# Another order for normalisation, weight casts and the split of q and k in a fused attention and MLP kernel

### Which function is being tuned?

```python
scores = scale * np.matmul(q, k.transpose(0, 1, 3, 2))       # 4 x 8 heads x 576 x 576, head size 64
scores = np.where(masks, scores, -1e9)                       # 32 keys back, or 128 back at every 4th
attn = np.exp(scores - max); attn = attn / (sum + 1e-9)
x = (attn @ v) as 2304 x 512
h = x @ w_in; g = np.maximum(0.01 * h, h); x = g @ w_out     # 512 x 2048, 2048 x 512
a = x @ w1; b = x @ w2; h = a * b @ w3; return h @ w_out     # 512 x 1024 twice, 1024 x 1024, 1024 x 512
```

### What was edited?

VectorE's normalisation of a group, which stood behind the casts and low parts of its slot, stands first in the same slot. The casts of the weights that VectorE made in the slots of a and b (16 of 56 per batch) are made by ACT in the same slots, ahead of its exponentials, and counted on a semaphore of their own, which GpSimd waits for where it needs them. For q and k of the next batch the load is asked for two slots sooner, and ACT's cast and GpSimd's low parts are placed five slots ahead of the scores and not three; in GpSimd's slot the low part of the weights goes ahead of those of q, k and v.

```diff
--- before.py
+++ after.py
@@ -98,6 +98,16 @@
 
 REST_X_AT = {6 + SLOTS * b: [b] for b in range(B - 1)}
 REST_X_AT[SLOTS * (B - 1) - 2] = [B - 1]
+
+
+def rounded_by_act(n):
+
+    return n >= LEAD and SLOT_AB <= (n - LEAD) % SLOTS < SLOT_Y
+
+
+def rounded(n):
+
+    return sum(rounded_by_act(m) == rounded_by_act(n) for m in range(n + 1))
 
 
 def groups_at(step, n):
@@ -215,6 +225,7 @@
         qk_landed = [sem(f"qk_landed{i}") for i in range(ATTN_RAW)]
         v_landed = [sem(f"v_landed{i}") for i in range(ATTN_RAW)]
         stored = [sem(f"stored{i}") for i in range(TMP)]
+        w_hi_by_act = sem("w_hi_by_act")
         w_hi_made, w_lo_made, block_used = sem("w_hi_made"), sem("w_lo_made"), sem("block_used")
         consts, late_consts = sem("consts"), sem("late_consts")
         qk_hi_made, q_lo_made, k_lo_made = sem("qk_hi_made"), sem("q_lo_made"), sem("k_lo_made")
@@ -330,9 +341,10 @@
             def load_slots():
 
                 for n in range(B * SLOTS):
-                    for b, g in groups_at(0, n):
-                        load_qk(b, g)
-                        load_v(b, g)
+                    for group in groups_at(0, n + 2):
+                        load_qk(*group)
+                    for group in groups_at(0, n):
+                        load_v(*group)
                     if n + LOAD_LEAD >= B * SLOTS:
                         continue
                     if n + LOAD_LEAD == SLOT_Y:
@@ -393,7 +405,7 @@
 
             def low_ring(count, slot, raw_slot):
 
-                pool.wait_ge(w_hi_made, count)
+                pool.wait_ge(w_hi_by_act if rounded_by_act(count - 1) else w_hi_made, rounded(count - 1))
                 pool.tensor_tensor(w_lo[:, slot, :], w_raw[:, raw_slot, :], w_hi[:, slot, :].bitcast(F32),
                                    ALU.subtract).then_inc(w_lo_made, 1)
 
@@ -428,13 +440,13 @@
                     low_ring(splits(0, s), s % RING, s % RAW)
 
             for n in range(B * SLOTS):
-                for group in groups_at(0, n + 3):
+                if n + LEAD < B * SLOTS:
+                    low_ring(n + LEAD + 1, (n + LEAD) % RING, (n + LEAD) % RAW)
+                for group in groups_at(0, n + 5):
                     low_k(*group)
                     low_q(*group)
                 for group in groups_at(0, n - 2):
                     low_v(*group)
-                if n + LEAD < B * SLOTS:
-                    low_ring(n + LEAD + 1, (n + LEAD) % RING, (n + LEAD) % RAW)
 
         def x_pieces(x, e, g):
 
@@ -582,6 +594,8 @@
             for n in range(B * SLOTS + 2):
                 b, stage, i = ended_at(n - 1) or (None, None, None)
                 b2, stage2, i2 = ended_at(n - 2) or (None, None, None)
+                for group in groups_at(0, n - 1):
+                    normalise(*group)
                 if stage == "x1":
                     low_x1(b, i)
                     if b == B - 1:
@@ -598,12 +612,10 @@
                     mask_and_max(*group)
                 for group in groups_at(1, n):
                     low_pt(*group)
-                if n + LEAD < B * SLOTS:
+                if n + LEAD < B * SLOTS and not rounded_by_act(n + LEAD):
                     high_ring(n + LEAD)
                 for group in groups_at(2, n):
                     low_x(*group)
-                for group in groups_at(0, n - 1):
-                    normalise(*group)
                 if stage2 == "h":
                     low_g(b2, i2)
                     if b2 == B - 1:
@@ -622,6 +634,12 @@
         def _(act):
             def copy(dst, src):
                 return act.activation(dst, src, ACT.Copy)
+
+            def high_ring(n):
+
+                act.wait_ge(w_landed[n % RAW], 16 * ((PRE_BLOCKS + n) // RAW + 1))
+                act.wait_ge(block_used, PRE_BLOCKS + n - RING + 1)
+                copy(w_hi[:, n % RING, :], w_raw[:, n % RAW, :]).then_inc(w_hi_by_act, 1)
 
             def high_qk(b, g):
                 t = g % 2
@@ -788,9 +806,11 @@
                     high_c(b, i)
                     if b == B - 1:
                         rest_high_c(i)
+                if n + LEAD < B * SLOTS and rounded_by_act(n + LEAD):
+                    high_ring(n + LEAD)
                 for group in groups_at(0, n):
                     exp(*group)
-                for group in groups_at(0, n + 3):
+                for group in groups_at(0, n + 5):
                     high_qk(*group)
                 for group in groups_at(0, n - 1):
                     high_v(*group)
```

### What did one profiled run look like?

One profiled execution on the slowest core, in us unless ns is written; L12 is line 12 of the kernel. 1 busy time (PEld: TensorE's weight loads), 2 busy tenths in 40 slices (PEclk: granted clock), 3 DMA queues, 4 the chain that ended last, 5 costly groups with the idle time before them and its releaser, 6 DMA issues.

```text
span 844.4 us, 12098 instructions
## 1 busy us (share of the span) xinstructions
PE 827.8 (98%) x4160; PEld 677.6 (80%) x4160; DVE 538.5 (64%) x964; ACT 349.5 (41%) x969; POOL 480.3 (57%) x384
## 2 busy tenths in 40 slices
PE   7999999999999999999999999999999999999998
PEld 3555887888888878888888788888888888888887
DVE  2888578768963687788735877798378831145620
ACT  3785445455632454456424444555244400022211
POOL 5654666767764658777746777777433443233310
PEclk9999999999999999999999999999999999999999
DMA  9872653554343444445344444543522222212001
GB/s 235 245 205 83 200 151 105 151 151 133 102 138 113 141 127 129 139 136 139 109 127 125 128 135 138 151 128 100 150 63 63 63 71 68 63 50 76 1 19 57
DMA packets 59004, 99.36 MB, mean 118 GB/s; under 512 B 8768, under 2 KB 19008, under 8 KB 58944
## 3 DMA queue, kind: packets, MB, share of 16 engines
q1 hardware_dynamic: 54528, 93.87, 40.1%
q10 hardware_dynamic: 4416, 4.72, 1.6%
HBM read 91.75 MB, written 6.82 MB: 117 GB/s over the span
## 4 chain that ended last, share of the span: by engine, by line
PE 84%; DVE 9%; ACT 3%; issue 2%; POOL 1%; DMA 1%; SPq 0%; ACTq 0%; DVEq 0%; POOLq 0%
PE unit_ps L886 64%; PE score_ps L909 5%; PE unit_ps L848 3%; PE o_ps L835 3%; PE o_ps L909 2%; PE turn_ps L909 2%; PE score_ps L814 2%; ACT probs L645 2%; PE turn_ps L822 2%; DVE probs L482 1%; DVE stats L485 1%; DVE probs L479 1%; DVE probs L494 1%; DVE stats L490 1%; ACT qk_hi L624 1%
## 5 line engine op out<-in xcount | busy, mean ns | idle before, releaser
L397 POOL TENSOR_TENSOR w_lo<-w_raw,w_hi 128x512 fp32r<-128x512 f32 x224 | 322.9, 1452 | 213.1 <-DVE w_hi L465 201.9
L886 PE MATMUL unit_ps<-x_hi,w_hi 128*128 128x512 f32 x512 | 200.9, 392 | 0.0
L886 PE MATMUL unit_ps<-x_lo,w_hi 128*128 128x512 f32 x512 | 200.2, 391 | 0.0
L886 PE MATMUL unit_ps<-x_hi,w_lo 128*128 128x512 f32 x512 | 199.4, 389 | 0.0
L886 PE MATMUL unit_ps<-g_hi,w_hi 128*128 128x512 f32 x384 | 151.5, 395 | 0.0
L886 PE MATMUL unit_ps<-g_lo,w_hi 128*128 128x512 f32 x384 | 150.5, 392 | 0.0
L886 PE MATMUL unit_ps<-g_hi,w_lo 128*128 128x512 f32 x384 | 149.6, 390 | 0.0
L465 DVE CAST w_hi<-w_raw 128x512 fp32r<-128x512 f32 x218 | 115.2, 542 | 36.7 <-PE unit_ps L886 14.0
L415 POOL TENSOR_TENSOR qk_hi<-qk_raw,qk_hi 128x448 fp32r<-128x448 f32 x48 | 60.3, 1257 | 111.0 <-ACT qk_hi L624 111.0
L886 PEld LDWEIGHTS unit_ps<-x_hi,w_lo 128*128 128x128 f32 x512 | 96.2, 188 | 20.7
L886 PEld LDWEIGHTS unit_ps<-x_hi,w_hi 128*128 128x128 f32 x512 | 96.3, 188 | 18.5 <-issue 0.2
(11 more groups left out here) (105 smaller groups left out, 1234.2 us busy)
## 6 DMA issues: line engine op xcount, KB each, us to landing
w_raw<-w SPq DMA_DIRECT2D x80, 256.0 KB, 2.8
qk_raw<-attn_qk SPq DMA_DIRECT2D x96, 208.0 KB, 4.0
w_raw<-w_in SPq DMA_DIRECT2D x64, 256.0 KB, 2.7
w_raw<-w_out SPq DMA_DIRECT2D x64, 256.0 KB, 2.6
w_raw<-w_c SPq DMA_DIRECT2D x32, 256.0 KB, 2.6
v_raw<-attn_v SPq DMA_DIRECT2D x48, 128.0 KB, 3.7
out_t<-tmp ACTq DMA_DIRECT2D x16, 256.0 KB, 3.1
m_raw<-w_last SPq DMA_DIRECT2D x8, 256.0 KB, 8.0
```

The costliest lines, as they stand in the source:

```text
L397: pool.tensor_tensor(w_lo[:, slot, :], w_raw[:, raw_slot, :], w_hi[:, slot, :].bitcast(F32), ALU.subtract).then_inc(w_lo_made, 1)
L886: last = pe.matmul(unit_ps[u % BANKS][:], w[:, s % RING, cols], m[:, k0 + k, 0:MAIN], start=first and k == 0 and n == 0, stop=final and k ...
```

### What were the times without the change?

| what | value |
|---|---|
| median of 3 runs | 848.05 us (847.38 to 848.09) |
| the profiled execution's own time | 846.32 us |
| its span | 844.4 us |
| TensorE (PE) busy | 827.8 us, 98% |
| VectorE (DVE) busy | 538.5 us, 64% |
| ScalarE (ACT) busy | 349.5 us, 41% |
| GpSimd (POOL) busy | 480.3 us, 57% |
| granted TensorE clock, mean | 1.0 of full |

### What was predicted before the run?

TensorE was taken to bound the kernel, busy 827.8 of 844.4 us. Removing 5.4 us of its idle time from 848.05 gives 842.65; with a little left, 842.9 us was expected, 841.9 to 845.0 in 8 of 10 cases.

### Faster or slower?

The edit hardly moved the run time (+0.45%).

The changed kernel took 850.93 us (849.2 to 852.85, 6 runs) against 847.3 us (846.48 to 848.09, 6 runs) before: a ratio of 1.0045, 95% interval 1.0035 to 1.0056. It is slower by 0.45%, where 0.6% faster was forecast.

What follows compares the result with a forecast made beforehand.

Steps and rivals of the forecast that it cites:

- the waits that were to go: In the first three batches' slots, after the next batch's attention begins: the turning's and scores' waits idle TensorE, 5.4 us together.
- 0.7 us at the longest: The scores' longest wait for GpSimd's low part of q, as the prediction read it.
- The sum: The forecast total: 848.05 - 5.4 = 842.65 us if all the idle time goes, with a little left for a rest.
- the turning's wait: TensorE's turning of the probabilities waits for VectorE's normalisation, 1.6 us at the longest; normalising first should remove it entirely.
- the other side: VectorE, held until ACT's exponentials end, delays later work: 15 us of new waits, about 858 us; slower given 0.04.
- Its other half: In that slower case, ACT's added casts help make a new wait of 1 us or more in many slots.
- bring nothing directly: Casts moved to ACT, 16 of 56 per batch, leave VectorE in slots where TensorE does not wait: no direct gain.
- q and k two slots sooner: Splitting q and k 24 matmuls sooner, near 5 us, far more than the 0.7 us the scores waited.
- The scores' wait: TensorE's scores wait for GpSimd's low part of q, put at 0.7 us at the longest.

### Why was the prediction wrong?

**The main cause.** The change put VectorE's normalisation, which must wait for ACT's exponentials, ahead of everything else in its slot, and so ahead of the multiplication a*b. ACT makes the high part of that product next, and idled for it: 35.1 us in the loop (90 to 604 us) against 4.4 before. Behind it ACT's high part of x came late, VectorE stood up to 3.74 us at the instruction that needs it, and TensorE then waited up to 2.3 us for the low part of the turned probabilities. With the multiplication alone put back ahead of the normalisation, and all else of the change kept, the kernel took 839.35 us in place of 850.93: this one order was worth 11.6 us and turned a gain of 0.99% into a loss of 0.45%.

**Right: the waits that were to go went.** TensorE's idle time of 1.8 us in each of three batches, from the turning that waited for the normalisation and the scores that waited for the low part of q, is gone: the three stretches of 30 us are busy for 30.00 us. The 5.4 us forecast for them is what the trace shows. That the scores waited "0.7 us at the longest" was read from the part before the loop; in the loop it was 0.2 us at a time. The sum, taken from the idle time, does not change by it.

**Half right: what removes the turning's wait.** The prediction gave it to the normalisation's new place. With the normalisation left where it was, and ACT's casts and the earlier q and k kept, the kernel took 841.87 us and 3.3 of the 4.7 us of that wait went all the same. In the second batch the normalisation began 0.8 us sooner after the exponentials, with ACT's cast of q and k out of the way, and its first operation took 0.16 us and not 0.99.

**Wrong, and the step that failed: the sum had no term for new waits.** The prediction worked out that the normalisation, put first in its slot, would end ahead of TensorE's need, and subtracted the 5.4 us. That was worked out in a slot of h and carried to all slots. What it steps over differs by slot: at the start of the attention a leaky maximum that itself waits for ACT, in the slots of a and b the multiplication that ACT waits for. There 8.24 us of idle time stand after the change where nothing stood before.

**Wrong: the chance of the other side.** The way to a slower kernel was named rightly, VectorE held at the head of a slot until the exponentials end and passing the delay on, but it was given 4 in 100. Nothing in the rows shown spoke for that figure: they were taken where TensorE waited before, not where the moved instruction would newly stand in the way. Its other half, that ACT's added casts help to make the wait, does not hold: without them the kernel is slower. Its size was put at 15 us of new waits; 8.2 us came. With them TensorE's clock fell to its lower level for a few microseconds, 1.7 us in the profiled execution, which a sum of idle time alone leaves out.

**Wrong: the casts "bring nothing directly".** With the 16 casts per batch back on VectorE the kernel took 857.73 us, 6.8 us more. TensorE did not wait in the slots of a and b before, but once the product came late there, VectorE's time was short in just those slots. What the casts bring where the product comes in time was not run.

**Half right: q and k two slots sooner.** The scores' wait went. But the cast of q and k (0.88 us on ACT) moved from behind the exponentials to behind the late product and ahead of x's high part. With loads, casts and low parts of q and k as before the changed kernel took 848.02 us, 2.9 us less, though the scores then waited 0.79 us at the start of each attention again.

**What stays open.** How often the clock falls after such an idle time was seen only as a mean per run (0.994 to 0.998). On the way to each of the three long waits two of VectorE's instructions ran longer beside one of GpSimd, by 2.1 us together; how much of the 2.3 us would be left without that was not separated from the order. The normalisation moved alone, without the other two parts, was not run.

### What carries over to other kernels?

When an instruction is moved forward in an engine's program, list what it steps over and who waits for those, in every stage that shares the code: an instruction that must wait for another engine, put ahead of one that this other engine needs next, can make the two wait for each other in turn. Put it behind what is ready and wanted elsewhere, and ahead of the rest; here that is after the multiplication and before the masks (839.35 us). And when several moves come in one change, run the change with each undone: here two of them alone gave 841.87 us, and the third, as it was placed, took it back to 850.93.

### What did the runs show of the hardware?

Idle time of 2.30 us on TensorE was followed, in the profiled execution, by a granted clock of 0.50 for some 3 us, with matmuls starting 0.43 us apart where 0.23 is usual, and another of 2.31 us was not. In the kernel with the casts back on VectorE the same followed a wait of 1.87 us, in one batch of three (0.50 from 422 to 424 us). The Trainium skill, page "TensorE: Matmul & The Clock Gate", section "Part 1: The HAM clock gate", names the two levels 2.4 and 1.2 GHz; the rows agree (1.00 and 0.50). Here the wait of 2.30 us so cost 4.0, 1.7 times its length. The runs of the changed kernel spread over 849.2 to 852.85 us at mean clocks of 0.998 to 0.994; those of the kernel with the multiplication first, 838.12 to 840.54 us, held 1.000.

VectorE's addition of 96 x 4 elements, when it began while an instruction of GpSimd ran, lasted until that had ended (in all eight cases from 300 to 420 us of the changed kernel, to 0.03 us). It took 0.17 us at 406.50, with GpSimd idle, and 1.21 us at 392.62, to 393.83, while GpSimd's low part of a weight block ran from 392.51 to 393.80. GpSimd's timeline of that stretch (start, duration, instruction):

```profile
392.51 1.29 POOL L409 TENSOR_TENSOR w_lo<-w_raw,w_hi 128x512 fp32r<-128x512 f32 x1
```

Not every instruction of VectorE was held so: the reduction to maxima (TENSOR_REDUCE) at 404.10 took its usual 0.68 us beside GpSimd's low part from 404.01 to 405.28. The Trainium skill, page "GPSIMD Engine Reference", section "Specifications", says that GpSimd shares its SBUF interfaces with VectorE, with contention for VectorE instructions in a two-port mode or with two inputs in SBUF; the end of the one at the end of the other agrees. Here it lengthened the normalisation by 1.0 us, and so, by an estimate from the order of the instructions, ACT's wait of 2.81 us for the product by as much.
